# One q scale per token, and three operations of the delta-rule step on other engines

## The edit

q gets one scale per token, the largest absolute value over all heads, in place of one per token and head. The factor fy that brings y back to scale is then one column, and ScalarE writes y_t from PSUM with it, in place of VectorE. The low half of the state (s_lo) goes from VectorE to GpSimd, between the third and fourth alo of the step; v's scaling (vs_t) goes from ScalarE to GpSimd, as its first work in the step. At the start of the second stage, the calls for the last chunk move in the same way. The loop and the order of all other work stay.

```diff
@@ norms and fy
-        norms = [sba(f"norms{i}", [P, 2 * H], F32) for i in range(NCH)]
-        fy = sba("fy", [P, H], F32)
+        norms = [sba(f"norms{i}", [P, 2 * H + 1], F32) for i in range(NCH)]
+        fy = sba("fy", [P, 1], F32)
...
@@ VectorE: sums, norm
-                v.tensor_reduce(norms[o % NCH][:, H:2 * H], kq[i][:, 1, :].rearrange("p (h d) -> p h d", h=H), AX.X, ALU.max,
+                v.tensor_reduce(norms[o % NCH][:, 2 * H:2 * H + 1], kq[i][:, 1, :], AX.X, ALU.max,
                                 apply_absolute_value=True).then_inc(sums_ok, 1)
...
-                v.tensor_scalar(norms[i][:, H:2 * H], norms[i][:, H:2 * H], TINY, 1.0 / KS, ALU.max, ALU.mult)\
-                    .then_inc(norm_ok, 1)
+                v.tensor_scalar(norms[i][:, H:2 * H], norms[i][:, 2 * H:2 * H + 1].to_broadcast([P, H]), TINY, 1.0 / KS,
+                                ALU.max, ALU.mult).then_inc(norm_ok, 1)
                 wait(dve, norm_ok, b, 3 * NCH, 3 * o + 2)
-                v.reciprocal(rnorms[:, :], norms[i][:, :]).then_inc(norm_ok, 1)
+                v.reciprocal(rnorms[:, :], norms[i][:, 0:2 * H]).then_inc(norm_ok, 1)
...
@@ VectorE: state_lo goes, y_out becomes y_scale (called at the end of the step)
-            def state_lo(b, c):
-                if c == NCH - 1:
-                    return
-                wait(dve, shi_ok, b, NCH - 1, c + 1)
-                wait(dve, s_ok, b, NCH - 1, c + 1)
-                v.tensor_tensor(s_lo[0:64, :], state[0:64, :], s_hi[0:64, :], ALU.subtract).then_inc(slo_ok, 1)
-
-            def y_out(b, c):
+            def y_scale(b, c):
                 wait(dve, y_ok, b, NCH, c)
-                v.tensor_scalar(fy[:, :], norms[c % NCH][:, H:2 * H], vmax[:, 2:3], 2.0**-10, ALU.mult, ALU.mult)\
+                v.tensor_tensor(fy[:, :], norms[c % NCH][:, H:H + 1], vmax[:, 2:3], ALU.mult)\
                     .then_inc(fy_ok, 1)
-                wait(dve, fy_ok, b, NCH, c + 1)
-                wait(dve, y_mm, b, NCH, c + 1)
-                wait(dve, y_st[c % 2], b, 16 * NCH // 2, 16 * (c // 2))
-                v.tensor_tensor(y_t[c % 2][:, :].rearrange("p (h d) -> p h d", h=H),
-                                bank_y[:, 0:HD].rearrange("p (h d) -> p h d", h=H), bc(fy[:, :], H, D), ALU.mult)\
-                    .then_inc(y_ok, 1)
...
                 if solve:
-                    y_out(b, g)
-                    state_lo(b, g)
+                    y_scale(b, g)
...
@@ VectorE: before the first solved step
-                    v.tensor_scalar(vmax[:, 2:3], bank_y[:, P:P + 1], TINY, None, ALU.max).then_inc(vscale, 1)
+                    v.tensor_scalar(vmax[:, 2:3], bank_y[:, P:P + 1], TINY, 2.0**-10, ALU.max, ALU.mult).then_inc(vscale, 1)
...
@@ ScalarE: scaled_v goes, y_out comes
-            def scaled_v(b, c):
-                wait(act, v_ld[c % RING], b, 16 * (NCH // RING), 16 * (c // RING + 1))
-                wait(act, r_ok, b, NCH, c)
-                a_.activation(vs_t[:, :], vraw[c % RING][:, :], ACT.Copy, scale=vmax[:, 3:4]).then_inc(vs_ok, 1)
+            def y_out(b, c):
+                wait(act, fy_ok, b, NCH, c + 1)
+                wait(act, y_mm, b, NCH, c + 1)
+                wait(act, y_st[c % 2], b, 16 * NCH // 2, 16 * (c // 2))
+                a_.activation(y_t[c % 2][:, :], bank_y[:, 0:HD], ACT.Copy, scale=fy[:, 0:1]).then_inc(y_ok, 1)
...
@@ ScalarE: emit (one step)
                 n, l = g + 2, g + 1
-                if solve:
-                    scaled_v(b, g)
...
                 if levels:
                     tt_evict(b, l, 5)
+                if solve:
+                    y_out(b, g)
...
@@ GpSimd
+            def scaled_v(b, c):
+                wait(pool, v_ld[c % RING], b, 16 * (NCH // RING), 16 * (c // RING + 1))
+                wait(pool, r_ok, b, NCH, c)
+                g_.tensor_tensor(vs_t[:, :], vraw[c % RING][:, :], vmax[:, 3:4].to_broadcast([P, HD]), ALU.mult)\
+                    .then_inc(vs_ok, 1)
+
+            def state_lo(b, c):
+                if c == NCH - 1:
+                    return
+                wait(pool, shi_ok, b, NCH - 1, c + 1)
+                wait(pool, s_ok, b, NCH - 1, c + 1)
+                g_.tensor_tensor(s_lo[0:64, :], state[0:64, :], s_hi[0:64, :], ALU.subtract).then_inc(slo_ok, 1)
...
@@ GpSimd: emit (one step)
                 n = g + 2
+                if solve:
+                    scaled_v(b, g)
                 if scale:
                     squares(b, g + 3)
...
                     a_lo(b, n, 2)
+                if solve:
+                    state_lo(b, g)
+                if prep:
                     a_lo(b, n, 3)
```

More of the change, by code:

```diff
@@ L1296, in _ @@
             reduce_angle(0, 0, 2)
-            y_out(*last)
+            y_scale(*last)
             z_low(0, 0, 0)
@@ L1545, in emit @@
                     tt_evict(b, l, 5)
+                if solve:
+                    y_out(b, g)
             def before(g):
                 act.wait_ge(pads, 1 if g == -3 else ZEROS)
-                if g == 0:
-                    act.wait_ge(vscale, 3)
             slots(act, emit, before)
@@ L1590, in u_hi @@
                 cast(ut_hi[:, d, tc], ut[:, d, tc], uthi_ok)
-            scaled_v(*last)
             x_hi(0, 0, 0)
@@ L1611, in _ @@
             token_hi(5)
+            y_out(*last)
             act.wait_ge(y_ok, STEPS)
@@ L1808, in before @@
                 pool.wait_ge(pads, 1 if g == -3 else ZEROS)
+                if g == 0:
+                    pool.wait_ge(vscale, 3)
             pool.wait_ge(const_ld, 16)
@@ L1841, in token_lo @@
                 g_.tensor_tensor(lo, raw, hi.bitcast(F32), ALU.subtract).then_inc(w_lo_pool, 1)
+            scaled_v(*last)
             x_lo(0, 0, 0)
```

## What the kernel has to compute

```python
k_n = k / (np.linalg.norm(k, axis=-1, keepdims=True) + 1e-06)
state = np.zeros((B, H, D, D))
for t in range(S):
    kt, vt, bt = k_n[:, :, t], v[:, :, t], beta[:, :, t, None]
    y[:, :, t] = np.einsum('bhd,bhde->bhe', q[:, :, t], state)
    v_old = np.einsum('bhde,bhd->bhe', state, kt)
    state = state + bt[:, :, :, None] * np.einsum('bhd,bhe->bhde', kt, vt - v_old)
```

## Where the time went without the edit

| what | value |
|---|---|
| time, median of 3 runs | 1057.99 us (1056.56 to 1063.93) |
| time of the profiled execution | 1057.72 us |
| its span in the trace | 1055.9 us |
| busy over the span: TensorE, VectorE, ScalarE, GpSimd | 85%, 65%, 49%, 49% |
| busy from 200 to 250 us, in the first stage: TensorE, VectorE, ScalarE, GpSimd | 40.37, 46.75, 39.70, 41.55 us of 50 |
| granted TensorE clock from 200 to 250 us | 1.00 of full speed |

### One profiled run, no edit

The page is one execution under the profiler, slowest core; times in us unless marked ns, Lnnn a source line. Parts: engine busy times, 40 slices in busy tenths (PEclk is TensorE's granted clock), DMA queues, the critical chain, the costliest instruction groups (busy, mean ns, idle before and its releaser), DMA issues.

```text
span 1055.9 us, 27611 instructions
## 1 busy us (share of the span) xinstructions
PE 895.9 (85%) x10771; PEld 831.3 (79%) x10771; DVE 687.3 (65%) x1057; ACT 516.8 (49%) x889; POOL 520.5 (49%) x440
## 2 busy tenths in 40 slices
PE   2687878777777878767989989898999999999998
PEld 1576767666666767657979979798999999999998
DVE  6799999899989999879692672925533333333331
ACT  3587878678777878755341331414422322322320
POOL 4778787778778787437461341614322222222210
PEclk9899999999999999999999999999999999999999
DMA  8011111121211123013102020024110110110000
GB/s 291 3 39 48 47 54 43 35 62 33 62 35 61 34 62 107 17 69 115 58 15 76 0 89 0 15 97 146 57 46 16 30 45 15 30 45 15 30 23 23
DMA packets 36908, 55.13 MB, mean 52 GB/s; under 512 B 6464, under 2 KB 33344, under 8 KB 36800
## 3 DMA queue, kind: packets, MB, share of 16 engines
q1 hardware_dynamic: 36800, 53.59, 15.7%
HBM read 39.42 MB, written 14.16 MB: 51 GB/s over the span
## 4 chain that ended last, share of the span: by engine, by line
PE 38%; issue 22%; DVE 18%; POOL 17%; ACT 3%; DMA 0%; POOLq 0%; DVEq 0%; SPq 0%; ACTq 0%
PE bank L829 11%; PE bank L831 11%; PE bank L830 11%; POOL alo L1769 5%; DVE r L1256 3%; POOL nat L1760 3%; POOL beta_mask L1744 3%; POOL ksq L1739 2%; POOL ub_t L1776 1%; DVE turns L1252 1%; POOL nat L1763 1%; DVE r L1254 1%; DVE turns L1250 1%; DVE z L1264 1%; DVE wfull L1051 1%
## 5 line engine op out<-in xcount | busy, mean ns | idle before, releaser
L1694 ACT ACTIVATE h_hi<-bank 128x384 fp32r<-128x384 f32 x96 | 47.3, 492 | 147.9 <-PE bank L831 147.9
L1769 POOL TENSOR_TENSOR alo<-wfull,ahi 128x512 f16<-128x512 f32 x96 | 111.4, 1164 | 8.3 <-ACT ahi L1433 7.6
L1067 DVE TENSOR_TENSOR zt<-bank,const 128x512 f16<-128x512 f32 x144 | 98.9, 687 | 23.3 <-PE bank L647 21.1
L1382 DVE SCALAR_TENSOR_TENSOR h_lo<-bank,h_hi 128x384 fp32r<-128x384 f32 x96 | 53.3, 557 | 93.2 <-ACT h_hi L1694 93.2
L1433 ACT ACTIVATE trit<-bank 128x512 f16<-128x512 f32 x144 | 85.6, 594 | 32.5 <-PE bank L676 29.1
L829 PE MATMUL bank<-wtok,z 128*128 128x384 f32 x288 | 97.9, 340 | 2.7 <-DVE z L1264 2.6
L829 PE MATMUL bank<-xn_hi,w_hi 128*128 128x384 f32 x288 | 96.4, 335 | 3.6 <-issue 2.5
L830 PE MATMUL bank<-wtok,z 128*128 128x384 f32 x288 | 97.0, 337 | 0.0
L831 PE MATMUL bank<-wtok,z 128*128 128x384 f32 x288 | 96.9, 337 | 0.0
L831 PE MATMUL bank<-h_hi,w_lo 128*128 128x384 f32 x288 | 96.3, 334 | 0.0
L829 PE MATMUL bank<-h_hi,w_hi 128*128 128x384 f32 x288 | 96.3, 334 | 0.0
(11 more groups left out here) (173 smaller groups left out, 2868.7 us busy)
## 6 DMA issues: line engine op xcount, KB each, us to landing
kq<-k_tokens SPq DMA_DIRECT2D x24, 192.0 KB, 2.5
kq<-q_tokens SPq DMA_DIRECT2D x24, 192.0 KB, 2.5
vall<-v_tokens SPq DMA_DIRECT2D x4, 1152.0 KB, 11.8
vraw<-v_tokens SPq DMA_DIRECT2D x24, 192.0 KB, 3.4
x_attention<-y_t SPq DMA_DIRECT2D x24, 192.0 KB, 1.9
xn<-x_attention SPq DMA_DIRECT2D x4, 1152.0 KB, 5.9
x_second<-ut SPq DMA_DIRECT2D x24, 192.0 KB, 1.9
x<-x_second SPq DMA_DIRECT2D x8, 576.0 KB, 4.2
```

The source lines that it names most:

```text
L1067: v.tensor_tensor(first_half(zt[lv], lv), compact(bank_z, lv), mask, ALU.mult).then_inc(z_sb, 1)
L1382: v.scalar_tensor_tensor(h_lo[:, f, :], banks[2 + f % 3][:, 0:TB], 0.0, h_hi[:, f, :].bitcast(F32), ALU.max, ALU.subtract).then_inc(hlo_ok, 1)
L1694: a_.activation(h_hi[:, f, :], banks[2 + f % 3][:, 0:TB], ACT.Relu).then_inc(hhi_ok, 1)
L1769: g_.tensor_tensor(alo[o % RING][part], wfull[u % 2][:, :, :], ahi[o % RING][part], ALU.subtract)\
```

## Expected

VectorE was taken to set the 17.51 us step, then r_t to wait for GpSimd: 11.54 + 5.52 + 0.15 = 17.21 us, 0.30 less, over about 20 steps 6 us. Predicted 1052 us, between 1038 and 1065.

## Timing with the edit

The kernel now needs 0.71% less time.

The kernel after the change takes 1051.92 us (median of 6 runs, 1049.76 to 1052.47) against 1058.45 us before (median of 6 runs). The ratio is 0.9929, with a 95% interval of 0.9905 to 0.9952: 0.7% faster. The profiled execution spans 1050.1 us, 5.8 us less than the 1055.9 us before.

What follows compares the result with a forecast made beforehand.

Steps and rivals of the forecast that it cites:

- 0.30 us a step over 20 steps: First stage: steady step falls from 17.51 to 17.21 us, over about 20 steps 6 us.
- VectorE's work sets the period: Steady first-stage step: VectorE works with hardly a gap and sets the 17.51 us period; GpSimd waits 0.81 us before ub_t.
- The step that failed: First-stage step: VectorE's gain turns into r_t waiting for GpSimd's scaled v, leaving only 0.30 us less a step.
- The new cycle: First-stage step after the change: 11.54 + 5.52 + 0.15 = 17.21 us, against 17.51 before.
- two hand-overs: First-stage step: handing over twice between GpSimd and VectorE costs some 0.15 us.
- some 2 us a step that it put down for VectorE alone: First-stage step: if VectorE alone counted, up to some 2 us of 17.51 would go.
- The run up to the scaled v: GpSimd, first-stage step: 9.80 us to the last alo plus s_lo 0.91 and v's scaling 0.83, 11.54 us from ub_t.
- From r_t to the end of u_t: VectorE, first-stage step: 5.52 us of dense work that the change leaves alone.
- The strongest way to end slower: First-stage step: two new GpSimd operations compete for SBUF, 1.2 us each; cycle 17.87 us, 0.36 longer, time about 1065 us.
- Nothing after the first stage: After the first stage: no effect of the change expected.

## Looking back

### Why the prediction was right, and where its reasons were wrong

**The time and its direction were right, by terms that cancelled.** The forecast was 1052 us, within 1% and slightly faster; measured were 1051.92 us, 0.7% below the kernel before. But the forecast made this of 0.30 us a step over 20 steps and nothing anywhere else. The trace has 0.65 us a step (17.51 to 16.86), 13.6 us over the 21 steps from the first solved chunk to the 22nd, and 7.8 us lost again: 3.7 us up to the first solved chunk and 4.2 us from the 22nd chunk to the end. That the total came within 0.1 us is luck.

**The main cause of the result is y's eviction leaving VectorE.** With that and the single q scale alone, s_lo on VectorE and v's scaling on ScalarE as before, the kernel took 1043.87 us (ratio 0.985) and a step 16.38 us, 1.13 us less than before. With the single q scale and y still evicted by VectorE it took 1056.41 us (ratio 0.9984, interval 0.9958 to 1.001) and a step 17.50 us. In both, fy is one column wide; that alone shortened only three of 21 steps, by some 1.1 us each.

**The other two moves together added nothing, because they pull opposite ways.** With them a steady step takes 16.86 us and the 21 steps 362.2 us; without them 16.38 and 361.6 us. s_lo on GpSimd costs: put back on VectorE, with v's scaling left on GpSimd, it gave 16.37 us a step, 355.0 us for the 21 steps and 1042.0 us for the kernel. v's scaling on GpSimd gains, though not in the steady step but at the start of each later batch, where VectorE copies the scaled v to r_t. With v scaled on ScalarE and s_lo on VectorE that copy met GpSimd's beta_mask and took 1.9 to 2.0 us, and the step 18.8 to 18.9 us; with v's scaling ahead of ksq and beta_mask on GpSimd it met ksq, took 0.9 us, and the step 16.4 us. Some 1.1 us of that is the copy; the rest went with a fall of TensorE's clock, whose cause stays open.

**Why one eviction of 0.56 us is worth 1.13 us.** s_lo is part of a loop that each step closes: s_lo, its product with k, a level product behind that on TensorE, the eviction of tri, r_t, u_t, ub_t, the new state, s_lo. VectorE did fy, y_t, s_lo in this order. fy lasts until GpSimd's third alo is done, whether it has eight columns (1.17 us) or one (1.16 us). Then y_t, which reads PSUM, ran while GpSimd's fourth alo began, and s_lo waited for that alo: 0.99 us. With y_t gone, s_lo starts right behind fy and takes 0.54 us. Of the 1.13 us, that is about 0.45; the rest is y_t's own turn and the short wait between fy and y_t. The same shows without any work taken off VectorE: with s_lo merely put ahead of y_t, a step fell from 17.50 to 16.91 us. So part of VectorE's busy time in the profile is waiting: a one-column fy takes 0.14 us when nothing is in its way, and 1.16 us in the steady step. That VectorE's work sets the period, as the forecast began, was true only with these waits counted as work. The Trainium skill says in "SBUF — State Buffer", section "Who interferes with whom", that a VectorE instruction with two SBUF inputs contends with a GpSimd instruction that reads SBUF, and that issue order decides which of the two blocks. The trace agrees in the main: after the change the one-column fy took 0.14 us at 69.41 us, ahead of an alo that began at 69.43, and 1.16 us at 242.82, behind an alo that began at 242.81 and ended at 243.97. One row does not fit by its start: before the change the eight-column fy at 65.76 us took 1.21 us, though the alo beside it began at 65.78.

**The step that failed: that all VectorE won would become a wait of r_t for the scaled v.** The new cycle was put at 11.54 us of GpSimd, 5.52 us of VectorE and 0.15 us for two hand-overs. The order of events was right: r_t does wait for the scaled v. The wait is 0.17 us, since r_t could not have come much sooner anyway; s_lo, on GpSimd too, was late. With v's scaling back on ScalarE a step was only 0.23 us shorter (16.63 us). And with v on GpSimd but s_lo back on VectorE a step took 16.37 us and the kernel 1042.0 us (ratio 0.9824): there v's scaling cost the steady step nothing. It was s_lo's move that cost: ready 2.01 us after fy's start in place of 1.62, 0.25 us a step by itself (16.38 to 16.63) and 0.49 us with v's scaling on GpSimd too (16.37 to 16.86). The forecast weighed the two only as GpSimd's load, and did not follow what waits for s_lo. Nor did any run show the some 2 us a step that it put down for VectorE alone: y_t alone off VectorE gave 1.13 us, y_t and s_lo off it, with v's scaling on ScalarE, 0.88 us.

**The mis-sized terms.** The run up to the scaled v is 11.35 us (235.38 to 246.73), not 11.54: s_lo, the fourth alo and the scaled v each begin 0.03 to 0.05 us before the operation ahead of them ends, 0.12 us in all, and the two alo and the scaled v take 0.07 us less than priced. Nor was GpSimd's run before the change quite without a gap (0.17 us behind the second alo); the sum, which goes by starts, holds that gap all the same. s_lo and the scaled v were priced well, at 0.91 and 0.83 us against 0.91 and 0.82. From r_t to the end of u_t it is 5.40 us in place of the 5.52 that was to stay, and the hand-overs take 0.11 in place of 0.15. The sum is 16.86 in place of 17.21 us.

**The strongest way to end slower did not come about.** It had the new operations take 1.2 us each beside VectorE; they take 0.91 and 0.82 us.

**"Nothing after the first stage", and nothing at its start, was wrong.** At the first solved chunk GpSimd stood idle for 1.15 us until v's scale was there, did the scaled v, and went on with other work (ksq, then beta_mask from 52.65 to 54.55 us, where it had begun at 50.97 before the change); VectorE's copy of the scaled v to r_t began in the middle of that, at 52.98, and ended only at 54.76: 1.78 us against 0.35 before. With v of this chunk alone scaled on ScalarE the copy took 0.58 us, the first ub_t came at 57.82 in place of 62.02 us and the kernel took 1047.28 us. That edit moved GpSimd's wait for v's scale along with v, so it does not tell the two apart. Of the 3.7 us about half goes with the copy, the other half with TensorE's clock (0.57 of full from 50 to 62 us, against 1.00 before). The copy did not lower the clock: it was at 0.50 from 51 us on, ahead of the copy, and below full in that stretch also in two runs with v on ScalarE throughout (0.72). The 4.2 us at the end go with the clock as well, as the last section shows; no run set the clock on purpose, so what lowered it stays open.

### What to carry to other kernels

Before an operation is moved to a less busy engine, follow what waits for its result: here the gain came from the one operation whose result no other engine needed soon (y), and the loop's own operation (s_lo) was worth most on the busy engine, at the right place in its order. When two engines get in each other's way in SBUF, the order on one of them can be worth as much as taking work off it. A move also shifts all that stands behind it on its new engine: v's scaling cost the steady step 0.23 us with s_lo on GpSimd, and with s_lo on VectorE the first step of each later batch was some 2.4 us shorter, as another operation then stood beside the copy. A forecast that comes out right on the total is worth checking step by step: here a step gained twice what was forecast, and the two ends of the stage gave it back.

### What the runs showed that was not expected

In these kernels a VectorE operation that stood right behind another one got ahead of GpSimd's waiting operation: s_lo took 0.54 us behind fy and 0.93 to 1.08 us with the PSUM eviction y_t between them, while GpSimd's pair of alo took 2.67 us in the first case and 2.37 in the second. In these rows, which of the two engines comes first is thus a matter of the order of the program.

The part from the 22nd ub_t to the end has nearly the same work in all kernels and took 620.6 to 627.7 us in the eight profiles. It goes with TensorE's mean granted clock over that part: 620.6, 621.7 and 622.0 us at 0.99 of full speed, 622.1, 624.4 and 625.9 us at 0.98, and 626.5 and 627.7 us at 0.97. The kernel before had 0.99 there and the kernel after 0.98. Such differences, up to 7 us, are as large as the whole result, so a change to the first stage is better judged by its steps than by the total, and by all of them: with v's scaling on ScalarE and s_lo on VectorE the steady step was 16.38 us, but one step of each later batch took 18.8 to 18.9 us.
